# Attention on TensorE: transposing probabilities in groups of three half tiles

## The diff under test

TensorE's program in a head is regrouped: in place of six steps with two transposed halves each there are four groups of three halves, with scores, V products, bit sums and the spread of the inverse sums between them. The rotation of the banks is listed in the new order. The programs of the other engines stay as they are.

```diff
--- before.py
+++ after.py
@@ -281,14 +281,14 @@
 
             for i in range(PAIRS):
                 for s in range(2):
-                    for t in range(QT):
-                        for o in range(2):
-                            take(tile_use(i, s, t, o), (0, 1) if last(i, s) and t >= EARLY[0] else (0, 1, 2))
-                        if t == s and i:
+                    for n in range(2 * QT):
+                        t, o = n // 2, n % 2
+                        take(tile_use(i, s, t, o), (0, 1) if last(i, s) and t >= EARLY[0] else (0, 1, 2))
+                        if n == OT - 1 and i:
                             take(inverse_use(i - 1, s))
-                        if s == 0 and t in (2, 5) and i < PAIRS - 1:
-                            take(bits_use(i + 1, t // 5))
-                        if last(i, s) and t == EARLY[0] - 1:
+                        if s == 0 and n % (2 * OT) == 2 * OT - 1 and i < PAIRS - 1:
+                            take(bits_use(i + 1, t // OT))
+                        if last(i, s) and n == 2 * EARLY[0] - 1:
                             held_by["early"] = holds[2]
             return bank_of, held_by
 
@@ -521,16 +521,15 @@
                                start=m == 0, stop=m == 1)
                 z.then_inc(s_ok, 1)
 
-            def transpose_probs(i, s, t):
-                n = (2 * i + s) * QT + t
-                pe.wait_ge(ex_ok, n + 1)
-                for o in range(2):
-                    use = tile_use(i, s, t, o)
-                    bank_read(use)
-                    for kt in range(OT):
-                        z = tr(turn[bank_of[use]][:, kt * P:(kt + 1) * P], prob[:, t % 3, (o * OT + kt) * P:(o * OT + kt + 1) * P],
-                               ident)
-                    z.then_inc(t_ok, 1)
+            def transpose_half(i, s, t, o):
+                if o == 0:
+                    pe.wait_ge(ex_ok, (2 * i + s) * QT + t + 1)
+                use = tile_use(i, s, t, o)
+                bank_read(use)
+                for kt in range(OT):
+                    z = tr(turn[bank_of[use]][:, kt * P:(kt + 1) * P],
+                           prob[:, t % 3, (o * OT + kt) * P:(o * OT + kt + 1) * P], ident)
+                z.then_inc(t_ok, 1)
 
             def probs_v(i, s, c, part):
 
@@ -570,26 +569,35 @@
                     scores(0, 0, t)
 
             def head(i, s):
-                for t in range(QT):
-                    transpose_probs(i, s, t)
-                    if t < OT and not first(i, s):
-                        part = *before(i, s), 1, t
-                    else:
-                        part = (i, s, 0, t - OT) if t >= OT else None
-                    if part and t in (1, 2, 4, 5):
-                        probs_v(*part)
-                    ahead(scores, i, s, t + 3)
-                    if part and t in (0, 3):
-                        probs_v(*part)
-                    if t == s and not opening(i):
+                for c in range(2):
+                    part = (i, s, 0) if c else (*before(i, s), 1)
+                    sums = c == 1 or not first(i, s)
+                    tiles = range(OT * c, OT * c + OT)
+                    halves = [(t, o) for t in tiles for o in range(2)]
+                    for t, o in halves[:OT]:
+                        transpose_half(i, s, t, o)
+                    ahead(scores, i, s, tiles[0] + 3)
+                    if sums:
+                        probs_v(*part, 0)
+                    if c == 0 and not opening(i):
                         spread_inverse(i - 1, s)
-                    if s == 0 and t in (2, 3, 5) and not (i == PAIRS - 1):
-                        for n in (range(2) if t == 5 else (t - 2,)):
-                            bit_sums(i + 1, t // 5, n)
-                    if last(i, s) and t == EARLY[0]:
+                    if c == 1 and s == 0 and i < PAIRS - 1:
+                        bit_sums(i + 1, 0, 1)
+                    if last(i, s) and c == 1:
                         bank_read("early")
-                    if last(i, s) and t in EARLY:
-                        hidden(0, 0, EARLY.index(t))
+                        hidden(0, 0, 0)
+                    ahead(scores, i, s, tiles[1] + 3)
+                    for t, o in halves[OT:]:
+                        transpose_half(i, s, t, o)
+                    if sums:
+                        probs_v(*part, 1)
+                        probs_v(*part, 2)
+                    ahead(scores, i, s, tiles[2] + 3)
+                    if s == 0 and i < PAIRS - 1:
+                        for n in range(2) if c else range(1):
+                            bit_sums(i + 1, c, n)
+                    if last(i, s) and c == 1:
+                        hidden(0, 0, 1)
 
             def head_tail():
                 for part in range(3):
```

## The program it belongs to

```python
def _attn_ref(q, k, v, proj):            # q, k, v: (2, 8, 768, 64), proj: (64, 6)
    q_bits = (np.einsum('bhsd,dk->bhsk', q, proj) > 0)
    k_bits = (np.einsum('bhsd,dk->bhsk', k, proj) > 0)
    # q_bucket, k_bucket: the six bits as a number
    mask = q_bucket[:, :, :, None] == k_bucket[:, :, None, :]
    scores = scale * np.matmul(q, k.transpose(0, 1, 3, 2))
    scores = np.where(mask, scores, -1e9)
    attn = np.exp(scores - max(scores))
    attn = attn / (sum(attn) + 1e-9)
    return np.matmul(attn, v)
# then x = g1(x @ w_in1) @ w_out1 and out = g2(x @ w_in2) @ w_out2
```

## Where the time went without the edit

| what | value |
| --- | --- |
| time, median of 3 | 763.61 us (762.83 to 764.31) |
| the profiled execution's own time | 763.38 us, span 761.6 us |
| TensorE matmul busy | 753.6 us, 99%, 3816 instructions |
| VectorE busy | 674.0 us, 89% |
| ScalarE busy | 578.2 us, 76% |
| GpSimd busy | 597.1 us, 78% |
| granted TensorE clock | full in all 40 slices |
| from 30 to 150 us: TensorE, VectorE, ScalarE busy | 119.59, 107.75, 103.20 of 120 us |

### Profiler output for the unedited kernel

One profiled execution on the slowest core, in us unless ns is written; L12 is line 12 of the kernel. 1 busy time (PEld: TensorE's weight loads), 2 busy tenths in 40 slices (PEclk: granted clock), 3 DMA queues, 4 the chain that ended last, 5 costly groups with the idle time before them and its releaser, 6 DMA issues.

```text
span 761.6 us, 11614 instructions
## 1 busy us (share of the span) xinstructions
PE 753.6 (99%) x3816; PEld 649.4 (85%) x3816; DVE 674.0 (89%) x749; ACT 578.2 (76%) x1051; POOL 597.1 (78%) x506
## 2 busy tenths in 40 slices
PE   8999999999999999999999999999999999999998
PEld 5999999999998788888888888888788888888886
DVE  6899899898996999998988889989999899859984
ACT  5888889888895677686655767789878887768874
POOL 6678798788735999889866799979987687748874
PEclk9999999999999999999999999999999999999999
DMA  7655655764610233100000012211200100010001
GB/s 195 168 105 158 172 145 130 188 162 105 155 46 2 55 102 93 29 0 2 1 0 1 1 56 71 70 54 56 73 11 1 56 1 0 1 55 1 2 1 55
DMA packets 35243, 49.11 MB, mean 64 GB/s; under 512 B 3720, under 2 KB 20360, under 8 KB 35184
## 3 DMA queue, kind: packets, MB, share of 16 engines
q1 hardware_dynamic: 35184, 48.38, 23.8%
HBM read 26.42 MB, written 3.15 MB: 39 GB/s over the span
## 4 chain that ended last, share of the span: by engine, by line
PE 60%; POOL 4%; DVE 2%; issue 1%; ACT 1%; POOLq 0%
PE bank L625 10%; PE bank L627 10%; PE bank L626 10%; PE bank L652 6%; PE bank L654 5%; PE bank L653 5%; PE bank L660 5%; PE bank L662 5%; PE bank L661 5%; DVE bank L1003 1%; POOL g_lo L1170 1%; POOL t_e L1162 1%; POOL t_g L1153 1%; POOL t_u L1148 0%; POOL x_lo L1183 0%
## 5 line engine op out<-in xcount | busy, mean ns | idle before, releaser
L1170 POOL TENSOR_TENSOR g_lo<-t_g,g_hi 128x512 fp32r<-128x512 f32 x96 | 125.1, 1303 | 62.7 <-ACT g_hi L813 62.7
L992 DVE RECIPROCAL bank<-t_d 128x512 f32<-128x512 f32 x48 | 160.9, 3352 | 12.6 <-ACT t_d L787 12.4
L1003 DVE RECIPROCAL bank<-t_e 128x512 f32<-128x512 f32 x48 | 160.8, 3351 | 1.5 <-POOL t_e L1162 1.5
L896 DVE TENSOR_SCALAR_CACHE_REDUCE prob<-ps_s 128x768 f32<-128x768 f32 x96 | 90.7, 947 | 7.0 <-PE ps_s L520 4.6
L625 PE MATMUL bank<-x_hi,w_b 128*128 128x512 f32 x240 | 93.5, 390 | 0.4 <-DVE t_g L1000 0.4
L627 PE MATMUL bank<-x_hi,w_b 128*128 128x512 f32 x240 | 93.4, 389 | 0.0
L626 PE MATMUL bank<-x_lo,w_b 128*128 128x512 f32 x240 | 93.4, 389 | 0.0
L692 ACT ACTIVATE prob<-prob,nmax 128x768 f32<-128x768 f32 x96 | 89.9, 937 | 3.3 <-DVE prob L896 2.7
L813 ACT ACTIVATE g_hi<-t_g 128x512 fp32r<-128x512 f32 x96 | 60.0, 625 | 27.8 <-DVE t_g L1006 25.9
L787 ACT ACTIVATE t_d<-t_u,cst 128x512 f32<-128x512 f32 x48 | 34.8, 725 | 60.2 <-POOL t_u L1148 38.3
L1148 POOL TENSOR_TENSOR t_u<-t_u,t_e 128x512 f32<-128x512 f32 x48 | 63.0, 1312 | 15.8 <-ACT t_u L774 15.0
(11 more groups left out here) (140 smaller groups left out, 2155.6 us busy)
## 6 DMA issues: line engine op xcount, KB each, us to landing
w_raw<-moe_w_in_dram SPq DMA_DIRECT2D x32, 256.0 KB, 2.7
w_raw<-moe_w_out_dram SPq DMA_DIRECT2D x32, 256.0 KB, 2.7
q_raw<-q_dram SPq DMA_DIRECT2D x8, 384.0 KB, 4.6
k_raw<-k_dram SPq DMA_DIRECT2D x8, 384.0 KB, 4.7
v_raw<-v_dram SPq DMA_DIRECT2D x8, 384.0 KB, 5.2
out_dram<-w_raw SPq DMA_DIRECT2D x12, 256.0 KB, 2.2
qb<-q_hi SPq DMA_DIRECT2D x15, 192.0 KB
qa<-q_hi SPq DMA_DIRECT2D x15, 192.0 KB
```

Of the source, the lines that this page charges most:

```text
L896: nc.vector.tensor_scalar(prob[:, t % 3, :].rearrange("p (o k) -> p o k", o=2), ps_s[:, t % 2, :, 0:HALF], MASKED, FAR, ALU.min, ALU.min, ...
L992: nc.vector.reciprocal(inverse[:, :], t_d[:]).then_inc(rc_ok, 1)
L1003: nc.vector.reciprocal(inverse[:, :], t_e[:, j, :]).then_inc(rc_ok, 1)
L1170: tt(g_lo[:, f % 4, :], t_g[:, f % 2, :], g_hi[:, f % 4, :].bitcast(F32), ALU.subtract).then_inc(gl_ok, 1)
```

## Expected

TensorE was taken as the attention stage's bound, ScalarE close behind: 1.9 us a pair of waits against 0.45 saved, about 1.4 lost, eight times less the last group, 10 us; forecast 773 us, range 763.5 to 781, slower 0.81.

## On the chip

The edit cost 3.4% of the run time.

The kernel went from 763.88 us to 789.54 us (788.87 to 790.51), medians of four runs each: 3.4% slower, ratio 1.0342, 95% interval 1.033 to 1.0354. Slower was forecast; the size, 25.7 us against 9, and the upper end of the range were not.

A forecast was written before the change was run, and what follows sets the result against it.

The forecast's parts named there:

- a wait of the third half: TensorE, attention: third half of a group waits for ScalarE's exponentials, 1.9 us a pair.
- The loop of ScalarE: ScalarE, from second group's start: copy, exponential, two copies, o_part's copy, exponential; ends at 4.2, with hand-over 4.3 to 4.4 us.
- Predicted waits: TensorE waiting for exponentials: about 0.8 us twice in each second head, 0.3 and 0 in first heads.
- the waiting half: TensorE reaches the next group's third half at 3.6 us, after group 0.9, V parts 1.4, scores 0.7, halves 0.57.
- The saving: TensorE, four groups fewer a pair: 0.64 us saved, about 0.2 given back, net 0.45 a pair, 3.6 over eight pairs.
- two distances, 0.32 and 0.25 us: TensorE: first three transposes after products take 0.32 us, next three 0.25; used for a switch cost of about 0.16 us.

## Review

### Why the direction was right and the size wrong

**The main cause.** The change transposes three half tiles back to back, and the rotation has three PSUM banks, one of which is held for a good part of each head by the bucket bits or by the spread inverse sums. The last half of such a group then goes into the bank of its own first half and waits until ScalarE has copied it and VectorE has subtracted it (1.01 us in the second heads, 0.59 at tile 3, where the copy alone frees it), or waits for the comparison of the bits (0.63 us). With 0.16 us at another place that is 2.4 of the 3.2 us a pair in such waits; steps of two halves, before the change, had 0.3. With bits and inverse sums written into banks that other results overwrite, so that they hold none, and all operations kept, the kernel took 775.18 us, 11.9 over the kernel before in place of 25.7: 13.8 us are the banks. In the last head the third bank goes to the MLP, and two groups there wait 2.2 us more for their banks, by the rows of the trace; no run took these away.

**Where the prediction left it out.** It forecast slower, by 9 us to 773, for a wait of the third half, and named only one thing that this half waits for: the exponentials. The step that failed is that list of waits: it never asked which bank the half writes, though the changed list of bank turns was in the diff and the page before names a reader of these banks (VectorE's subtraction, `pt_lo`) as what the transposes waited for. The missing term is 2.4 us a pair, some 17 us over seven pairs; with the 0.84 us a pair for the exponentials, some 6 us, and the last head it makes up most of the 25.7. That the direction came out right is only in part the merit of the reasoning: the wait it named is real and no gain stood against it, but it is the smaller part of the loss.

The Trainium skill, "PSUM — Partial Sum Buffer", section "PSUM bank collisions raise a hardware error", says that accesses to PSUM are to be guarded by semaphore by bank and quadrant of partitions, not by address. A half fills all partitions of its bank, so the 128 unused columns beside it are no place for another transfer while the half is being read; no run here shows the collision.

**The loop of ScalarE: right mechanism, size off.** The prediction added up a chain on ScalarE: from the start of every second group of TensorE a copy, an exponential, two copies, the copy of `o_part` and the exponential for the third half of the next group. Put at 4.3 to 4.4 us, it was 4.3 in the trace (a group at 194.30, the half that waits for it at 198.61). Predicted waits were 0.8, 0.8, 0.3 and 0, 1.9 us a pair; measured were 0.53 and 0.31, 0.84 in all. TensorE was reckoned at the waiting half after 3.6 us and needs 3.76, since a half costs 0.325 us and not 0.25 to 0.32. At the two other places no wait for exponentials shows, with the banks free either. With the exponentials put ahead of `o_part` and the banks left alone, the kernel took 786.15 us, 23.2 over the kernel before: 2.4 us came back, not 10. With the banks free as well the same edit gave 0.6 us, so these waits are not added up; when one goes, the V products wait for ScalarE's copies.

**The saving: there was none.** Fewer switches between products and transposes were to save 0.16 us each, 3.6 us in all. That came from two distances, 0.32 and 0.25 us, for equal rows of three transposes. The trace records the first product behind transposes 0.08 us early and makes it 0.08 longer; counted across, six transposes and two products take 1.00 us, which is 6 x 0.1085 + 2 x 0.1735. In both kernels such edges without a wait leave 0.00 to 0.03 us. The change had no gain to set against its waits.

**What stays open.** With the banks of bits and inverse sums free 11.9 us remain over the kernel before. Some 1.7 of them are the bank waits of the last head (2.2 us, 0.45 before); about 9 stand as 1.2 to 1.5 us in each of the seven pairs before it. A likely reading, not shown by a run, is that TensorE, VectorE (90% busy in this stage before) and ScalarE (86%) have less slack between a group and the next than the steps of two halves gave. Whether a regrouping with three banks could do without these waits was not tried.

### What to carry to other kernels

Before transfers are put back to back, count the buffers that they need at once, with the other users of the same rotation in them: a burst of n needs n free ones, and the last one otherwise pays a full round trip of its own first. Take the price of a switch from distances that reach across both edges of a group, not from one row's start. And where one engine's order is changed and the others' stays, walk each buffer and each product through their programs, not just the one that looks closest.

### What the runs showed of the hardware that was not expected

VectorE's multiplication of two SBUF operands, 128x384, took 1.88 us while GpSimd ran a subtraction of 1.81 us, and 0.55 where GpSimd was idle or where one operand lay in PSUM; the comparison with one SBUF operand took 0.41 to 1.83 us where PSUM gave a steady 0.61. With an operand in PSUM it made no difference what GpSimd did: VectorE's subtraction at 171.44 in the trace after took 0.56 us in the middle of the same GpSimd subtraction (170.51 to 172.34). An experiment that swaps a PSUM operand for one in SBUF is therefore no neutral one.

The Trainium skill, "SBUF — State Buffer", section "SBUF: two separate sides", says that VectorE and GpSimd share a pair of ports under an exclusive lock, which a VectorE operation with two SBUF inputs needs against a GpSimd operation that reads SBUF, and that whoever comes second waits. The trace agrees: the multiplication went from 172.76 us to 174.6, behind the end of GpSimd's subtraction at 174.2.

Transposes of 128x128 in fp32 follow one another every 0.1085 us, though each is recorded as lasting 0.27, and mixing them with products cost nothing: six transposes and two products took 1.00 us, the sum of their distances.
